# Attention and two MLPs on one core: two value blocks and their fold move one slot later, token scaling moves behind the keys' split

**Profile.** The page is one execution under the profiler, slowest core; times in us unless marked ns, Lnnn a source line. Parts: engine busy times, 40 slices in busy tenths (PEclk is TensorE's granted clock), DMA queues, the critical chain, the costliest instruction groups (busy, mean ns, idle before and its releaser), DMA issues.

```text
span 671.7 us, 11153 instructions
## 1 busy us (share of the span) xinstructions
PE 664.6 (99%) x4168; PEld 654.8 (97%) x4168; DVE 434.5 (65%) x591; ACT 416.5 (62%) x747; POOL 434.2 (65%) x440
## 2 busy tenths in 40 slices
PE   7999999999999999999999999999999999999998
PEld 7999999999999999999999999999999999999998
DVE  5999999999999856413796166115991463137961
ACT  4888898898888966545454366445544465355441
POOL 6868686686867537666665666666666666666653
PEclk9999999999999999999999999999999999999999
DMA  6775457564554234443543654444444544444432
GB/s 146 182 165 130 107 128 178 124 156 107 124 133 117 83 101 130 126 131 99 153 126 96 158 171 126 126 126 125 126 126 126 173 125 126 126 110 142 126 104 85
DMA packets 43349, 86.75 MB, mean 129 GB/s; under 512 B 6688, under 2 KB 9312, under 8 KB 43296
## 3 DMA queue, kind: packets, MB, share of 16 engines
q1 hardware_dynamic: 40768, 83.32, 46.9%
q10 hardware_dynamic: 2528, 2.72, 1.2%
HBM read 74.78 MB, written 2.40 MB: 115 GB/s over the span
## 4 chain that ended last, share of the span: by engine, by line
PE 96%; POOL 2%; DMA 1%; DVE 1%; SPq 0%; issue 0%; ACT 0%; POOLq 0%
PE ps L848 21%; PE ps L849 21%; PE ps L850 21%; PE ps L807 11%; PE ps L794 10%; PE ps L784 5%; PE ps L785 5%; DMA q_raw<-in_qT 1%; PE ps L778 1%; PE ps L780 1%; PE ps L779 1%; POOL w_lo L371 0%; DVE prob L749 0%; PE ps L920 0%; POOL q_sum L340 0%
## 5 line engine op out<-in xcount | busy, mean ns | idle before, releaser
L434 POOL TENSOR_TENSOR w_lo<-k_raw,w_hi 128x512 fp32r<-128x512 f32 x204 | 268.1, 1322 | 160.4 <-ACT w_hi L459 160.3
L459 ACT CAST w_hi<-k_raw 128x512 fp32r<-128x512 f32 x204 | 125.2, 619 | 135.4 <-PE ps L850 123.3
L848 PE MATMUL ps<-xt_hi,w_hi 128*128 128x384 f32 x480 | 161.3, 336 | 0.0
L849 PE MATMUL ps<-xt_lo,w_hi 128*128 128x384 f32 x480 | 160.4, 334 | 0.0
L850 PE MATMUL ps<-xt_hi,w_lo 128*128 128x384 f32 x480 | 160.4, 334 | 0.0
L848 PE MATMUL ps<-big_hi,w_hi 128*128 128x384 f32 x336 | 113.3, 337 | 0.0
L850 PE MATMUL ps<-big_hi,w_lo 128*128 128x384 f32 x336 | 113.0, 336 | 0.0
L849 PE MATMUL ps<-big_lo,w_hi 128*128 128x384 f32 x336 | 113.0, 336 | 0.0
L465 ACT CAST big_hi<-ps 128x512 fp32r<-128x512 f32 (+1 forms) x144 | 88.8, 642 | 31.0 <-PE ps L794 30.8
L621 DVE TENSOR_SCALAR_CACHE_REDUCE prob<-ps 128x1152 f32<-128x1152 f32 x72 | 97.8, 1358 | 12.2 <-PE ps L785 9.4
L628 DVE TENSOR_TENSOR big_lo<-ps,big_hi 128x512 fp32r<-128x512 f32 (+1 forms) x144 | 102.2, 750 | 2.4 <-ACT big_hi L465 1.5
(11 more groups left out here) (73 smaller groups left out, 863.1 us busy)
## 6 DMA issues: line engine op xcount, KB each, us to landing
k_raw<-in_w_stream SPq DMA_DIRECT2D x204, 256.0 KB, 2.7
q_raw<-in_qT SPq DMA_DIRECT2D x30, 288.0 KB, 4.8
v_raw<-in_v SPq DMA_DIRECT2D x16, 288.0 KB, 5.4
k_raw<-in_kT SPq DMA_DIRECT2D x15, 288.0 KB, 4.4
kt<-w_hi SPq DMA_DIRECT2D x15, 288.0 KB, 3.3
kt<-w_lo SPq DMA_DIRECT2D x15, 288.0 KB, 4.3
out_x<-prob ACTq DMA_DIRECT2D x12, 192.0 KB, 3.6
inv_wide<-inv_rows SPq DMA_DIRECT2D x8, 144.0 KB, 4.1
```

Of the source, the lines that this page charges most:

```text
L434: g.tensor_tensor(w_lo[:, s, :], w_raw[:, s, :], w_hi[:, s, :].bitcast(F32), ALU.subtract).then_inc(w_ready.sem, 1)
L459: a.copy(w_hi[:, s, :], w_raw[:, s, :]).then_inc(whi_ok.sem, 1)
L848: mm(dst, wh, hi_of(k), start=first and n == 0, stop=False)
L849: mm(dst, wh, lo_of(k), start=False, stop=False)
```

**Old kernel.**

| | before |
|---|---|
| time, median of 3 runs | 674.02 us |
| the profiled execution: its time | 673.46 us |
| the profiled execution: its span | 671.7 us |
| TensorE matmul busy | 664.6 us (99%) |
| VectorE busy | 434.5 us (65%) |
| ScalarE busy | 416.5 us (62%) |
| GpSimd busy | 434.2 us (65%) |
| granted TensorE clock | 9 tenths or more in all 40 slices (mean 1.0) |
| chain of waits, by engine | PE 96%, POOL 2%, DMA 1%, DVE 1% |
| DVE busy in 188 to 216 us of the span, about one pair | 25.91 us of 28.00 |

**Task.**

```python
q_pool = q.reshape(B, H, S // 2, 2, D).mean(axis=3)
scores = scale * np.matmul(q_pool, k.transpose(0, 1, 3, 2))
attn = np.exp(scores - np.max(scores, axis=-1, keepdims=True))
attn = attn / (np.sum(attn, axis=-1, keepdims=True) + 1e-09)
x = np.matmul(attn, v)                       # then (tokens, features)
h = x @ w_in
x = (np.maximum(h, 0) + np.log1p(np.exp(-np.abs(h)))) @ w_out
xn = x / np.sqrt(np.mean(x * x, axis=-1, keepdims=True) + 1e-06) * rms_g
g = xn @ w_gate
out = (g * (1 / (1 + np.exp(-g))) * (xn @ w_val)) @ w_out2
```

**Patch.** Value blocks 7 and 8 of the last value step of a pair (head 1, 320-column part, low) are computed in slot 4 of the next pair and no longer in its slot 3. The copy and fold of that part go from slot 4 to slot 5, and the fold again stands ahead of that slot's maximum. On GpSimd, x_norm of pair i-2 is issued behind the keys' split of pair i and no longer ahead of it. The number of matmuls, copies and folds is unchanged.

```diff
--- before.py
+++ after.py
@@ -38,10 +38,11 @@
 
 
 HIGH, LOW = True, False
-SLOT_V = {4: [(0, 0, HIGH, 0, 6)], 5: [(0, 0, HIGH, 6, KB), (0, 0, LOW, 0, 3)], 6: [(0, 0, LOW, 3, KB)],
+SLOT_V = {4: [(1, 1, LOW, 7, KB), (0, 0, HIGH, 0, 6)], 5: [(0, 0, HIGH, 6, KB), (0, 0, LOW, 0, 3)], 6: [(0, 0, LOW, 3, KB)],
           7: [(0, 1, HIGH, 0, KB)], 8: [(0, 1, LOW, 0, KB)], 0: [(1, 0, HIGH, 0, KB)], 1: [(1, 0, LOW, 0, KB)],
-          2: [(1, 1, HIGH, 0, KB)], 3: [(1, 1, LOW, 0, KB)]}
-SLOT_FOLD = {7: (0, 0), 0: (0, 1), 2: (1, 0), 4: (1, 1)}
+          2: [(1, 1, HIGH, 0, KB)], 3: [(1, 1, LOW, 0, 7)]}
+SLOT_FOLD = {7: (0, 0), 0: (0, 1), 2: (1, 0), 5: (1, 1)}
+FOLD_AHEAD = 5
 SLOT_X = 6
 WARM_UP = 9
 BANK = 512
@@ -393,13 +394,13 @@
             def split_pair(i):
 
                 first = i == 0
-                if i >= 2:
-                    x_norm(i - 2)
                 pool.wait_ge(kq_free.sem, kq_free.more())
                 if first:
                     pool.wait_ge(q0_in.sem, q0_in.more(2 * 16))
                 else:
                     split_keys(i)
+                    if i >= 2:
+                        x_norm(i - 2)
                     second_values()
                 if i >= 2:
                     x_lo(i - 2)
@@ -646,10 +647,10 @@
 
             def head_pair(i):
                 for k in range(NK):
-                    if k == SHARED and i > 0:
+                    if k == FOLD_AHEAD and i > 0:
                         fold(i - 1, *SLOT_FOLD[k])
                     maximum(k, ps_s1 if k == 1 and i == 0 else ps_s)
-                    if k in SLOT_FOLD and k != SHARED and (SLOT_FOLD[k] == (0, 0) or i > 0):
+                    if k in SLOT_FOLD and k != FOLD_AHEAD and (SLOT_FOLD[k] == (0, 0) or i > 0):
                         fold(i if SLOT_FOLD[k] == (0, 0) else i - 1, *SLOT_FOLD[k])
                     if k >= 2 or i > 0:
                         transposed_lo((k - 2) % NK)
```

**Effect.** The changed kernel takes 679.57 us, the median of four runs (678.98 to 680.18), against 674.0 us before, also four runs. It is slower by 5.6 us, or 0.8%. The profiled execution takes 679.13 us, with a span of 677.3 us (before 671.7).

What follows compares the result with a forecast made beforehand. The prediction took TensorE as the bound (busy 99% of the span), with VectorE setting its cadence inside a slot. 1.02 - 0.35 = 0.67 us later in each of seven pairs gave 4.7 us: 678.7 us, range 676.6 to 680.3.

Steps and rivals of the forecast that it cites:

- the new chain: Slots 4 to 5: from maximum through exponent, copy and fold to the next maximum, 3.86 us against 2.84 before.
- The gain in slot 3: Two value blocks leave slot 3: slot 4's scores start 0.31 us earlier, its maximum about 0.35 us earlier.
- GpSimd's order: Keys' split starts earlier, token scaling comes before its reader in slot 6; TensorE waits for neither, counted as zero.
- The way to the other side: Copy gets in before the exponent, fold costs nothing, 0.35 us gained seven times, about 671.6 us; chance of faster 0.06.

**Why the prediction was right.**

**The main cause.** The addition (fold) of slot 5 stands ahead of that slot's maximum on VectorE, and it needs a copy that ScalarE runs only after slot 4's exponent. TensorE can't write the next scores before the maximum has read the last ones. In the changed kernel slot 5's maximum starts 3.92 us after slot 4's, where it was 2.84 us before, and TensorE stands still for up to 0.74 us in each of seven pairs (5.2 us in all). Two kernels show the cause. With the copy alone moved ahead of the exponent, the changed kernel took 674.71 us, level with the 674.37 us of the kernel before in the runs beside it. With the two value blocks put back in slot 3 and the fold left in slot 5, it took 681.29 us, so the loss belongs to the place of copy and fold and not to the blocks.

**The direction and the time.** The forecast was 678.7 us, slower, within 676.6 to 680.3; measured were 679.57 us. It read the new chain off the old trace: the same copy and fold ran one slot earlier there, where nine shared matmuls nearly covered them. It counted 1.51 us from slot 4's maximum to the exponent, 1.38 on to the copy and 0.97 on to slot 5's maximum, 3.86 us in all. The second and third steps measured 1.38 and 0.97 us, the first 1.57, so that it is 3.92 in all.

**The gain in slot 3, and the small error.** The forecast had slot 4's scores 0.31 us earlier and its maximum 0.35 us earlier, and set the whole 0.35 us against the longer chain. Slot 3 became 0.29 us shorter, and the maximum follows the slot's start by 1.77 us instead of 1.83, together 0.35 us. But only the 0.29 us reach the chain. The exponent waits for ScalarE's high parts of slot 4's transposes and not for the maximum alone, and it starts 3.34 us after slot 4's first scores matmul in both kernels. So the chain became 1.02 us longer, as forecast, and 0.29 us came off it: 0.73 us, where the forecast has 0.67.

**The sum.** Forecast: 0.67 us for each of seven pairs, 4.7 us. Measured: 0.72 us, 5.0 us, in slots 3 to 6. "Later slots have no slack on TensorE that gives it back" held: slot 6 takes 2.81 us in both kernels, and from the third pair on no other slot changed by more than 0.02 us. Of the 5.6 us between the profiled spans, 0.6 arose before slot 3 of the second pair, where the change has not yet touched TensorE, VectorE or ScalarE; its cause is open. Against the 25 runs of the kernel before at 674.37 us, the loss is 5.2 us, and seven times the longer pair (29.37 against 28.64 us) is 5.1. The same product fits the other kernels: 0.3 us with the copy ahead of the exponent (0.3 measured), 1.8 us with the fold behind slot 5's maximum (1.8), and 7.2 us with the blocks back in slot 3 (6.9).

**GpSimd's order counted as zero.** With that alone changed the kernel took 674.41 us against 674.37 us. In the changed kernel the scaling starts without a wait for its inverse sums (199.06 us, right behind the split of the keys), where GpSimd stood idle for 6.03 us ahead of it in the kernel before; that idle time had cost nothing.

**The way to the other side was priced wrongly.** The forecast said that with the copy ahead of the exponent "0.35 us is gained seven times, for about 671.6 us". That kernel was run and took 674.71 us. The step that fails took the earlier start of slot 4 as a gain to keep. The two blocks are the same work in either slot: slot 3 gave 0.29 us, slot 4 took back 0.21 and slot 5 0.14. All that such a move can win is TensorE's waiting, and there was little. The shortest that slots 3 to 6 became in any of these kernels, with the blocks in slot 3, is 3.36, 3.28, 2.76 and 2.81 us, together 12.21 against 12.36 before. That would be 0.15 us in a pair, about 1 us in all; it is an estimate, as no kernel that was run has all four at once.

The Trainium skill, "PSUM — Partial Sum Buffer", section "Engine vs sequencer instructions", says that the queues of ScalarE, VectorE and GpSimd are strictly first in, first out. The traces agree: with the two blocks back in slot 3 the copy's input was complete at about 194.2 us, yet the copy ran at 198.75, behind an exponent (197.38) that it does not depend on.

**What to carry to other kernels.**

Before moving a small operation one slot later, follow it back over every engine's queue to what it will stand behind there, and add that chain up from the rows of the place where it runs now. Beside a long stage an operation can be nearly free: beside slot 4's nine matmuls of scores this copy and fold cost 0.07 us (3.35 against 3.28 without them). Beside slot 5's six matmuls they stopped TensorE. TensorE was busy for 99% of the span here, so moving matmuls between slots could win at most the short waits that were left. The order of two instructions on a helper engine cost more than that: copy before or after exponent made 4.9 us of difference (674.71 against 679.57).

**What the runs showed that I had not expected.**

The start-up is less regular than the rest. Slot 7 of the first pair started between 26.05 and 28.88 us in the six profiled executions of six kernels, though nothing that was edited runs before it. From the third pair on, most slots repeat within 0.02 us. So a difference of up to 0.4% between single executions (2.8 of 674 us) can arise in that stretch alone.
